# ScalarE's cast of w_out's next tile, moved from behind g's high part to behind a step's relu

## What was changed

In the first tile (mm == 0) ScalarE's cast of w_out's tile f + 1 stood at place 0 of step f, behind the high part of g of the step before. It now stands at place 12, directly behind the relu and ahead of the groups of place 12. What is computed, and how many instructions there are, stays the same.

```diff
                     for place in range(24):
                         if place == 12:
                             nonlinear(mm, f)
+                            if mm == 0 and f + 1 < NF:
+                                split_w_out_hi(f + 1)
                         for g in AT.get(24 * step + place, ()):
                             group(*g)
                         if place == 0:
                             split_g_hi((step - 1) // NF, (step - 1) % NF)
-                            if mm == 0 and f + 1 < NF:
-                                split_w_out_hi(f + 1)
                             if mm == M0 - 1:
```

## The program it belongs to

```python
# attention: chunks of 32 queries, context 16 left, 8 right, 8 memory tokens
scores = scale * np.matmul(q_c, k_full.transpose(0, 1, 3, 2))
a = np.exp(scores - max); a = a / (sum(a) + 1e-09)
out[:, :, c_start:c_end] = np.matmul(a, v_full)
# first net
h = x @ w_in;  r = np.maximum(h, 0.0);  g = s * (r * r) + b;  y = g @ w_out
# second net
h = y @ w_in2; g = h * (1.0 / (1.0 + np.exp(-1.702 * h)));     out = g @ w_out2
```

## Where the time went without the edit

| | |
|---|---|
| median of 3 runs | 1173.05 us (1172.13 to 1174.3) |
| the profiled execution, its own time | 1171.89 us |
| its span | 1170.1 us |
| TensorE matmuls busy | 1161.2 us (99%) |
| TensorE weight loads busy | 1015.6 us (87%) |
| VectorE busy | 905.1 us (77%) |
| ScalarE busy | 667.9 us (57%) |
| GpSimd busy | 352.6 us (30%) |
| granted TensorE clock | 1.0 |

### One profiled run, no edit

The page is one execution under the profiler, slowest core; times in us unless marked ns, Lnnn a source line. Parts: engine busy times, 40 slices in busy tenths (PEclk is TensorE's granted clock), DMA queues, the critical chain, the costliest instruction groups (busy, mean ns, idle before and its releaser), DMA issues.

```text
span 1170.1 us, 19044 instructions
## 1 busy us (share of the span) xinstructions
PE 1161.2 (99%) x6026; PEld 1015.6 (87%) x6026; DVE 905.1 (77%) x2261; ACT 667.9 (57%) x1787; POOL 352.6 (30%) x356
## 2 busy tenths in 40 slices
PE   8999999999999999999999999999999999999998
PEld 5899999999988888888888888888888888888887
DVE  7787878878887887668898777879577888677663
ACT  6887766766766765454456554447344555444452
POOL 4753111111111111324642134640246421244300
PEclk9999999999999999999999999999999999999999
DMA  8763222322332241113334434224233234222231
GB/s 151 167 156 69 65 57 58 78 57 51 66 69 64 51 112 23 36 44 113 130 89 129 105 106 144 59 77 135 85 96 124 82 104 130 85 69 73 73 117 63
DMA packets 167688, 104.25 MB, mean 89 GB/s; under 512 B 99495, under 2 KB 144039, under 8 KB 167591
## 3 DMA queue, kind: packets, MB, share of 16 engines
q1 hardware_dynamic: 166368, 102.82, 33.0%
q10 hardware_dynamic: 1223, 0.23, 0.1%
HBM read 89.26 MB, written 13.76 MB: 88 GB/s over the span
## 4 chain that ended last, share of the span: by engine, by line
PE 95%; ACT 1%; DMA 1%; POOL 1%; DVE 1%; issue 0%; SPq 0%; POOLq 0%; DVEq 0%
PE psum L949 26%; PE psum L906 22%; PE psum L908 22%; PE psum L881 14%; PE psum L826 3%; PE psum L849 3%; PE psum L837 2%; PE psum L814 1%; PE psum L813 1%; PE psum L750 1%; DMA result<-in_moe_w_out_dram 1%; DMA result<-in_moe_w_in_dram 0%; PE psum L775 0%; ACT arena_raw L1061 0%; POOL weights L646 0%
## 5 line engine op out<-in xcount | busy, mean ns | idle before, releaser
L949 PE MATMUL psum<-weights 128*128 128x512 f32 (+1 forms) x1344 | 337.6, 386 | 0.0
L949 PEld LDWEIGHTS psum<-weights 128*128 128x128 f32 x1344 | 252.2, 188 | 49.1
L908 PE MATMUL psum<-g_hi,weights 128*128 128x384 f32 (+1 forms) x768 | 223.4, 363 | 0.0
L881 PE MATMUL psum<-arena,weights 128*128 128x384 f32 (+1 forms) x960 | 215.7, 360 | 0.0
L1484 DVE TENSOR_TENSOR arena_raw<-psum,arena_raw 128x512 f32<-128x512 f32 (+1 forms) x160 | 109.0, 681 | 84.3 <-PE psum L949 82.5
L881 PEld LDWEIGHTS psum<-arena,weights 128*128 128x128 f32 x960 | 166.4, 188 | 8.8 <-DVE ffn L1441 0.2
L693 POOL TENSOR_TENSOR arena_raw<-arena_raw,small 96x256 f32<-96x256 f32 x96 | 58.6, 610 | 302.8 <-DVE small L1399 302.8
L908 PEld LDWEIGHTS psum<-g_hi,weights 128*128 128x128 f32 x768 | 139.3, 188 | 8.8
L908 PE MATMUL psum<-g_lo,weights 128*128 128x384 f32 (+1 forms) x384 | 138.3, 360 | 0.0
L663 POOL TENSOR_TENSOR arena_raw<-arena_raw 128x256 f32<-128x256 f32 x32 | 30.4, 949 | 305.9 <-DMA arena_raw<-in_moe_w_in_dram 188.1
L906 PE MATMUL psum<-weights,g_hi 128*128 128x512 f32 x384 | 118.2, 389 | 0.0
(11 more groups left out here) (128 smaller groups left out, 2118.0 us busy)
## 6 DMA issues: line engine op xcount, KB each, us to landing
arena_raw<-in_moe_w_out_dram SPq DMA_DIRECT2D x128, 256.0 KB, 4.0
arena_raw<-in_moe_w_in_dram SPq DMA_DIRECT2D x64, 256.0 KB, 3.2
arena_raw<-in_k_dram SPq DMA_DIRECT2D x31, 240.0 KB
arena_raw<-in_v_dram SPq DMA_DIRECT2D x30, 240.0 KB
arena_raw<-x_scratch SPq DMA_DIRECT2D x3, 2048.0 KB, 10.1
arena_raw<-in_q_dram SPq DMA_DIRECT2D x31, 192.0 KB
out_dram<-result SPq DMA_DIRECT2D x5, 1024.0 KB, 5.1
result<-in_moe_w_in_dram SPq DMA_DIRECT2D x16, 256.0 KB, 4.1
```

Of the source, the lines that this page charges most:

```text
L881: last = nc.tensor.matmul(dst, w[:, kt * P:(kt + 1) * P], x, start=(kt + i == 0), stop=(kt == KT - 1 and i == 2))
L908: last = nc.tensor.matmul(acc[c][:, 0:n], w[:, piece], g, start=start, stop=stop)
L949: last = nc.tensor.matmul(bank_of[bank][:, 0:width(i)], w[:, k * P:(k + 1) * P], x[:, k, :], start=(k + t == 0), stop=(k == 1 and t == 2))
```

## A guess before measuring

TensorE was taken to bound the kernel (1161.2 us busy of 1170.1). Gains of 1.2, 0.5 and 0.5 us sum to 2.2; less charges of 0.5 and 0.2, net 1.5 us, so 1171.6 us, range 1170.2 to 1173.6.

## On the chip

Change in run time: -0.24%.

The changed kernel takes 1170.94 us in the median of 16 runs (1170.25 to 1171.61), the kernel before beside it 1173.57 us (1172.13 to 1175.33). The ratio is 0.9976, 95% interval 0.9969 to 0.9982: 2.6 us by the medians, 2.8 us by the ratio. The kernel before scatters over 3.2 us, the changed one over 1.4 us.

A forecast was written before the change was run, and what follows sets the result against it.

The forecast's parts named there:

- TensorE's two long waits: TensorE waiting for ScalarE's normalized probabilities in steps 3 and 13 of the first tile, taken as 1.28 us each.
- the term of step 3: First tile, step 3: of TensorE's wait only some 0.5 us goes, as the cast still precedes the next copy and normalization.
- Step 13's: First tile, step 13: normalization comes up to 1.6 us earlier, so all of TensorE's wait goes, about 1.2 us.
- The small waits: Four small TensorE waits for probabilities in the first tile, together 0.9 us, of which about 0.5 us was expected to go.
- The new wait: GpSimd's first normalization, after its last w_out subtraction, comes about 1.8 us later and may delay TensorE; 0.5 us charged.
- The other charge: Groups directly following the relu in the first tile have 0.6 us more before them; 0.2 us charged.

## Afterwards

### Why the prediction was right, and where its sizes were off

The prediction was a gain of 1.5 us, to 1171.6 us, in a range of 1170.2 to 1173.6; measured were 1170.94 us and a gain of 2.6 us. Its direction and its mechanism held, and its sizes were low. The time came out closer than the gain (0.7 us off, and 1.1 us) because the kernel before measured 1173.57 us where the prediction had started from 1173.05: that is luck. It gave 0.76 to a time within 0.2% and 0.17 to a gain of more; the ratio, 0.9976, lies in the second, with an interval that reaches into the first (0.9982).

- **The main cause.** In the kernel before, ScalarE casts w_out's next tile right behind g's high part, and in steps 3 and 13 of the first tile that tile's load has not landed. ScalarE goes through its instructions in order, so the copy and the normalization behind the cast wait too, and TensorE waits for them. With the cast moved in just these two steps the kernel took 1171.34 us, ratio 0.9975, which by the ratio is all of the gain; with it moved in the eleven others alone, 1173.29 us, ratio 0.9994 with an interval that holds 1. With the cast's work kept at place 0 but done a step later, when the load has landed, step 13's wait fell from between 1.06 and 1.85 us to 0.21 us. So what was in the way there was the load's wait more than the cast's 0.6 us. The Trainium skill, "Trainium Architecture — The Big Picture", section "Inside one NeuronCore", says that each engine has its own instruction stream and synchronizes with others by semaphores; the traces agree: in the kernel before the cast's 0.97 us of idle time at 100.60 held work for TensorE that did not need w_out.

- **Where the prediction fell short: a length was taken from one profile.** It took the waits of the load as 0.49 and 0.97 us, and TensorE's two long waits as 1.28 us each. Over five profiles in which the cast of the step stood at its old place, the load's wait was 0.49, 0.78, 0.52, 1.17 and 1.68 us in step 3 and 0.97, 0.77, 1.45, 1.46 and 0.91 us in step 13 (the last of each with doubled casts). TensorE's wait in step 3 was 1.28, 2.23, 1.83 and 2.06 us where each cast was done once, 1.85 us in the mean, and with the cast moved 0.77, 0.86, 0.90, 1.22, 0.81 and 1.22 us, 0.96 us in the mean: the term of step 3, put at 0.5 us, is worth 0.9 us. Step 13's, put at 1.2 us, is the mean of 1.28, 1.06, 1.85 and 1.76: 1.5 us, all of which goes. The warning was at hand: the profiled execution took 1171.89 us beside a median of 1173.05, under every one of the three timed runs, whose lowest was 1172.13.

- **The small waits** were put at 0.5 us. The three that went sum to 0.17 + 0.21 + 0.24 = 0.6 us in the first profile, and in the second the same kind sums to 0.60 + 0.19 + 0.26 + 0.15 = 1.2 us; 0.9 us in the mean.

- **The new wait** was forecast and came where it was forecast: GpSimd's first normalization comes behind its last subtraction, and TensorE waited 0.48 us for it, where 0.5 us were charged. With step 14's cast back at its old place, or GpSimd's subtraction put behind that normalization, the wait was gone from the profile. The other charge, 0.2 us for groups directly behind the relu, did not show as a new wait: of the changed kernel's two waits on ScalarE, step 3's fell and step 2's stayed (0.32 us, 0.31 before). Step 2's went only when the cast stood behind the group of the step.

- **The sum with these sizes**: 0.9 + 1.5 + 0.9 - 0.5 = 2.8 us, where 2.6 us (medians) and 2.8 us (ratio) were measured. It is a sum of means over a few profiles, and it leaves out the clock, so its closeness is partly luck.

- **What the prediction did not have: the clock.** Of 88 executions of the kernel before that were timed beside the experiments, 57 had a granted TensorE clock of 1.0, with a median of 1173.33 us, and 31 a mean clock of 0.999 or 0.998, with a median of 1174.80 us. In the six kernels with step 3's cast moved to behind the relu or the group (each cast done once), 75 executions have a clock of 1.0 but for two of 0.999 (1171.25 and 1173.09 us). With every cast done twice at the old place, one profile shows what such an execution can hold: TensorE idle for 2.36 us in step 3, and then half the clock for some 3.4 us, about 1.7 us lost. So some 2.4 us of the gain are there at full clock (1173.33 to 1170.94), and the rest goes with executions in which the clock fell. No profile of the kernel before itself was taken of such an execution, so for it this is argued and not shown.

- **What came beside it.** The scatter of the kernel before, 3.2 us over 16 runs, fell to 1.4 us. Landing times of loads that no longer reach TensorE by this way, and the clock, would both do that; no run parts the two.

- **Still open.** TensorE's remaining 0.8 to 1.2 us in step 3 stay even with no cast between relu and normalization (0.91 us). There ScalarE waits 1.39 us for VectorE's gate; just before it two of VectorE's operations run about 1.4 us longer together than where no GpSimd subtraction is beside them, but no run took that away. Whether a better place for the cast beats the changed kernel (1170.45 us against 1170.95 us in the same session) is within the intervals.

### What to carry to other kernels

An instruction that waits for a load holds everything behind it on its engine: put it behind the work that the bottleneck engine wants next, and look for it first by idle times "<-DMA" on engines that are not the bottleneck, and by a DMA share in the chain that ended last. Waits for a load differ between executions, so before sizing one, compare the profiled execution with the timed ones; if it lies under them, its waits are probably short ones in sum (each by itself can still be longer than in the next profile: step 13's was 1.28 and then 1.06 us). Read the granted clock of each timed execution too: a few of 0.998 can hold part of the difference. Follow a delayed instruction to the engine that waits for it in turn: the half step of delay brought no new wait in twelve steps and one of 0.48 us in the last, where another engine had new work queued behind it.

### What the runs showed of the hardware

Some of VectorE's operations stretch when a GpSimd subtraction runs beside them. In the changed kernel (timeline, GpSimd and VectorE) the same 96x2 operation takes 0.17 us when GpSimd is between a cast and a subtraction, and 1.25 us inside a subtraction:

```profile
38.78 0.61 POOL L644 CAST weights<-result 128x512 fp32r<-128x512 f32 x1 [5.04 <-DMA result<-in_moe_w_in_dram]
39.45 0.17 DVE L1395 TENSOR_SCALAR small<-small 96x2 f32<-96x2 f32 x1 [0.45 <-ACT arena_raw L1061]
...
44.22 1.62 POOL L651 TENSOR_TENSOR weights<-result,weights 128x512 fp32r<-128x512 f32 x1
44.61 1.25 DVE L1395 TENSOR_SCALAR small<-small 96x2 f32<-96x2 f32 x1
```

It ends at 45.86 us, GpSimd's subtraction at 45.84 us. Between 30 and 120 us of this trace, nine of these operations began outside a subtraction and took 0.15 to 0.17 us; eleven began inside one, and ten of them took 0.59 to 1.25 us and ended 0.02 to 0.03 us after it. Likewise g's low part (384 columns from two operands in SBUF) took 0.62 us mostly and up to 1.64 us. The reciprocal of the same 96x2 (0.16 us each time) and the gate, which reads one of its operands from PSUM, never stretched. The changed kernel's first tile, the gate's line (durations in ns, min/median/max):

```profile
L1441 DVE SCALAR_TENSOR_TENSOR ffn<-psum,columns,ffn x16: 617/618/619, 35.9 to 112.2; 128x384 f32<-128x384 f32 x16
```

The Trainium skill, "SBUF — State Buffer", section "SBUF: two separate sides", calls the ports that VectorE and GpSimd share an exclusive lock: the one that starts first holds it for its whole instruction, against those of VectorE's operations that read two inputs from SBUF or run in a mode with two ports. The end times and g's low part agree with that; no run here took the subtractions away to show it.

TensorE's clock: with every cast done twice at the old place, the granted clock of one execution was 1.0 while TensorE stood idle until 50 us, 0.5 (1.2 GHz) from there for some 3.4 us while it worked, and 1.0 again from 54 us on.
